# Delta-rule attention with two mixtures of experts: the blocks' inverse in one read per pair, the crossing of halves in the second product, keys and queries issued by SyncE

## The edit

T16 and TT16 become one tile TK, filled by one transfer per pair of sets, in which both variants of one row lie together; no halves are crossed on the way. The first product takes 16 columns of the inverse instead of 32 and goes to one PSUM bank without crossing; its eviction masks it with a scalar per row and adds the unit matrix, so the second product gives W whole. The second product crosses the halves. W is then a copy on ScalarE, where before it was an addition on VectorE. All loads of keys and queries move from ScalarE's to SyncE's program, and the issue of the values stands later in ScalarE's slot. The rows of beta come in four transfers instead of eight.

```diff
                     for p in range(NPAIR):
                         for g in range(2):
                             h = g * NPAIR + p
                             for r in range(2):
                                 for j in range(2):
-                                    mm = pe.matmul(ET[quarter(r ^ g, j), g, p * C2:(p + 1) * C2], LP[quarter(r, j), b % RING, 0, h, C2 * j:C2 * j + C2],
-                                                   T16[quarter(r, j), b // 2 % 2, b % 2, h], start=True, stop=True)
+                                    mm = pe.matmul(ET[quarter(r, j), 0, h * 16:(h + 1) * 16], LP[quarter(r, j), b % RING, 0, h, C2 * j:C2 * j + C2],
+                                                   TK[quarter(r, j), b // 2 % 2, b % 2, h, 0, 0:16], start=True, stop=True)
...
-                                    mm = pe.matmul(ET[quarter(f, j), g, P + p * C2:P + (p + 1) * C2], EB[quarter(f, j), h], TT16[quarter(f, j), b // 2 % 2, b % 2, h],
-                                                   start=True, stop=True)
+                                    mm = pe.matmul(ET[quarter(r ^ g, j), g, P + p * C2:P + (p + 1) * C2], EB[quarter(r, j), h],
+                                                   TK[quarter(r, j), b // 2 % 2, b % 2, h, 1], start=True, stop=True)
...
ScalarE:
-            keys_in(0)
-            queries_in(0)
-            keys_in(1)
...
             for n in range(SLOTS):
                 a, b, c = stages(n)
                 if n % 2 == 0 and n // 2 + 1 < CHUNKS:
-                    keys_in(n // 2 + 2)
                     square(n // 2 + 1)
-                if n % 2 == 1:
-                    values_in(n // 2 - 1)
...
                 if a is not None and a + 1 < NS:
                     mask_beta(a + 1)
+                if n % 2 == 1:
+                    values_in(n // 2 - 1)
+                if b is not None:
+                    act.wait_ge(pe_t, b + 1)
+                    act.copy(heads(W[:, b % 2]), pairs(ET[:, :, P:2 * P])).then_inc(ev_w, 1)
+                if a is not None and a + 1 < NS:
                     turned(a + 1)
-                    if a % 2 == 0:
-                        queries_in(a // 2 + 2)
...
VectorE:
                     dve.wait_ge(pe_e, b + 1)
-                    dve.tensor_tensor(heads(EB[:, :, :]), pairs(ET[:, :, 0:P]), bc(lvl[:, :].unsqueeze(1).unsqueeze(1), [P, 2, NPAIR, C2]), ALU.mult).then_inc(ev_e, 1)
+                    dve.scalar_tensor_tensor(EB[:, :, 0:16], ET[:, 0, 0:16 * H].rearrange("p (h n) -> p h n", h=H), lower[:, 0:1],
+                                             bc(unit32[:, 0:16].unsqueeze(1), [P, H, 16]), ALU.mult, ALU.add).then_inc(ev_e, 1)
...
-                if b is not None:
-                    dve.wait_ge(pe_t, b + 1)
-                    dve.tensor_tensor(heads(W[:, b % 2]), heads(TT16[:, b // 2 % 2, b % 2]), pairs(ET[:, :, P:2 * P]), ALU.add).then_inc(ev_w, 1)
...
SyncE:
+            def load_swapped(dst, src, m, arrived):
+                for f in range(2):
+                    for g in range(2):
+                        heads_in = src.rearrange("b (h g) t d -> g (b h) t d", g=2)[g, H * f:H * f + H, m * C:(m + 1) * C]
+                        sp.dma_start(dst[half(f ^ g)].rearrange("p x (h g) d -> p g (x h) d", g=2)[:, g, :, 0:D],
+                                      heads_in.rearrange("h p d -> p h d")).then_inc(arrived, 16)
+
+            def keys_in(m):
+                if m < CHUNKS:
+                    at_least(sp, pe_s, 2 * (m - K_RING) + 2)
+                    load_swapped(k_sb[:, m % K_RING], k, m, k_in[m % 2])
+
+            def queries_in(m):
+                if m < CHUNKS:
+                    at_least(sp, ev_tr, 4 * (m - 2) + 4)
+                    load_swapped(q_sb[:, m % 2], q, m, q_in[m % 2])
...
                 sp.wait_ge(inv_out, 32 * m + 32)
                 at_least(sp, ev_w, 2 * (m - 2) + 2)
-                whole = tinv_dram[m % 2].rearrange("(h g) i k c -> k (g i) h c", g=2 * NB)
-                sp.dma_start(T16[:, m % 2].rearrange("p x h c -> p (x h) c"), whole[0]).then_inc(t_in[m % 2], 16)
-                for x in range(2):
-                    even, odd = H * x, H * x + NPAIR
-                    sp.dma_start(TT16[:, m % 2, x, 0:NPAIR], whole[1, :, even:even + NPAIR]).then_inc(t_in[m % 2], 16)
-                    for f in range(2):
-                        sp.dma_start(TT16[half(f), m % 2, x, NPAIR:H], whole[1, half(1 - f), odd:odd + NPAIR]).then_inc(t_in[m % 2], 16)
...
+                sp.dma_start(TK[:, m % 2].rearrange("p x h k c -> p (x h) (k c)"),
+                             tinv_dram[m % 2].rearrange("(h g) i k c -> (g i) h (k c)", g=2 * NB)).then_inc(t_in[m % 2], 16)
+
+            keys_in(0)
...
+            queries_in(0)
+            keys_in(1)
+            queries_in(1)
...
             for m in range(CHUNKS):
                 rows_out(2 * m)
+                keys_in(m + 2)
                 rows_out(2 * m + 1)
                 diagonal_in(m)
+                queries_in(m + 2)
                 if m == 0:
                     sp.wait_ge(zero_out, 64)
                 else:
                     inverse_in(m - 1)
```

More of the change, by code:

```diff
@@ L83, in attention @@
         MB = sb("MB", [P, 2, H, 2, C])
-        T16 = sb("T16", [P, 2, 2, H, C2])
-        TT16 = sb("TT16", [P, 2, 2, H, C2])
+        TK = sb("TK", [P, 2, 2, H, 2, C2])
         EB = sb("EB", [P, H, C2])
@@ L92, in attention @@
         bet_row = sb("bet_row", [16, CHUNKS, 2, C])
-        bet = sb("bet", [P, CHUNKS, 2, H])
+        bet = sb("bet", [P, CHUNKS, 2, 2, NPAIR])
         sq = sb("sq", [P, 2 * H, D])
@@ L101, in attention @@
         mask = sb("mask", [P, C])
-        lvl = sb("lvl", [P, C2])
-        s_const, s_mz, zeroed, masks_in = sem("s_const"), sem("s_mz"), sem("zeroed"), sem("masks_in")
+        unit32 = sb("unit32", [P, C2])
+        lower = sb("lower", [P, 1])
+        s_const, s_mz, zeroed, masks_in, units_in = sem("s_const"), sem("s_mz"), sem("zeroed"), sem("masks_in"), sem("units_in")
         s_beta, s_bt, bet_rdy = sem("s_beta"), sem("s_bt"), sem("bet_rdy")
@@ L146, in _ @@
             pe.wait_ge(s_const, 1)
-            pe.wait_ge(s_beta, 128)
+            pe.wait_ge(s_beta, 64)
             for m in range(CHUNKS):
@@ L197, in _ @@
                 if b is not None:
-                    pe.wait_ge(t_in[b // 2 % 2], 112 * (b // 4 + 1))
+                    pe.wait_ge(t_in[b // 2 % 2], 16 * (b // 4 + 1))
                     at_least(pe, ev_w, b)
@@ L221, in _ @@
                             h = g * NPAIR + p
-                            for f in range(2):
+                            for r in range(2):
                                 for j in range(2):
-                                    mm = pe.matmul(ET[quarter(f, j), g, P + p * C2:P + (p + 1) * C2], EB[quarter(f, j), h], TT16[quarter(f, j), b // 2 % 2, b % 2, h],
-                                                   start=True, stop=True)
+                                    mm = pe.matmul(ET[quarter(r ^ g, j), g, P + p * C2:P + (p + 1) * C2], EB[quarter(r, j), h],
+                                                   TK[quarter(r, j), b // 2 % 2, b % 2, h, 1], start=True, stop=True)
                     mm.then_inc(pe_t, 1)
@@ L271, in mask_beta @@
                 for h in range(H):
-                    ins = act.activation(MB[:, s % 2, h, 0, :], mask[:, :], ACT.Copy, scale=bet[:, s // 2, s % 2, h:h + 1])
+                    ins = act.activation(MB[:, s % 2, h, 0, :], mask[:, :], ACT.Copy, scale=bet[:, s // 2, h // NPAIR, s % 2, h % NPAIR:h % NPAIR + 1])
                 ins.then_inc(mb_rdy, 1)
[L275 to L289, removed]
             def values_in(m):
@@ L303, in _ @@
             act.wait_ge(s_bt, 1)
-            act.copy(bet[:, :, :, :].rearrange("p c x h -> p (c x h)"), UY[:, 0, 0:CHUNKS * 2 * H]).then_inc(bet_rdy, 1)
+            act.copy(bet[:, :, :, :, :].rearrange("p c g x q -> p (c g x q)"), UY[:, 0, 0:CHUNKS * 2 * H]).then_inc(bet_rdy, 1)
             act.wait_ge(bet_rdy, 1)
@@ L310, in _ @@
             turned(0)
-            queries_in(1)
             for n in range(SLOTS):
@@ L383, in _ @@
                         dve.wait_ge(s_const, 3)
+                        dve.tensor_copy(EB[:, :, :], bc(unit32[:, :].unsqueeze(1), [P, H, C2])).then_inc(units_in, 1)
+                        dve.wait_ge(units_in, 1)
                     dve.wait_ge(pe_e, b + 1)
-                    dve.tensor_tensor(heads(EB[:, :, :]), pairs(ET[:, :, 0:P]), bc(lvl[:, :].unsqueeze(1).unsqueeze(1), [P, 2, NPAIR, C2]), ALU.mult).then_inc(ev_e, 1)
+                    dve.scalar_tensor_tensor(EB[:, :, 0:16], ET[:, 0, 0:16 * H].rearrange("p (h n) -> p h n", h=H), lower[:, 0:1],
+                                             bc(unit32[:, 0:16].unsqueeze(1), [P, H, 16]), ALU.mult, ALU.add).then_inc(ev_e, 1)
                 if c is not None:
@@ L395, in _ @@
                     dve.tensor_tensor(heads(UB[:, :, :]), pairs(UY[:, :, 0:ZC]),
```

(29 more changed lines are left out.)

## The computation

```python
k_n = k / (np.linalg.norm(k, axis=-1, keepdims=True) + 1e-06)
for t in range(S):
    kt, vt, bt = (k_n[:, :, t], v[:, :, t], beta[:, :, t, None])
    y[:, :, t] = np.einsum('bhd,bhde->bhe', q[:, :, t], state)
    v_old = np.einsum('bhde,bhd->bhe', state, kt)
    state = state + bt[:, :, :, None] * np.einsum('bhd,bhe->bhde', kt, vt - v_old)
...
x = _moe_ref(x=x, **moe_kwargs)
return _moe2_ref(x=x, **moe2_kwargs)
```

## Baseline

| | us |
|---|---|
| median of 3 runs (lowest to highest) | 857.13 (855.05 to 859.53) |
| the profiled execution: time, span | 857.5, 855.8 |
| PE, DVE, ACT, POOL busy in the span | 635.7, 208.0, 179.2, 189.2 |
| outputs of attention copied to x_rows, first to last start | 90.4 to 357.5 |

### One profiled run, no edit

One profiled execution on the slowest core, in us unless ns is written; L12 is line 12 of the kernel. 1 busy time (PEld: TensorE's weight loads), 2 busy tenths in 40 slices (PEclk: granted clock), 3 DMA queues, 4 the chain that ended last, 5 costly groups with the idle time before them and its releaser, 6 DMA issues. The chain is left out here.

```text
span 855.8 us, 26292 instructions
## 1 busy us (share of the span) xinstructions
PE 635.7 (74%) x11754; PEld 559.8 (65%) x11755; DVE 208.0 (24%) x426; ACT 179.2 (21%) x462; POOL 189.2 (22%) x492
## 2 busy tenths in 40 slices
PE   2445867677676766667800699999999999998964
PEld 2334756666665756655400699999999999995422
DVE  2323243434343332222320311000110011105203
ACT  3433233333233220002250200001000000003102
POOL 2055355324522544001064000000000000002740
PEclk9999657766668676557955899999999999999978
DMA  5579657665655545206534813040340412404886
GB/s 114 100 113 130 100 97 110 82 102 96 107 76 85 86 75 74 34 4 251 193 112 146 288 47 127 21 147 13 134 147 0 147 44 103 147 0 149 333 294 221
DMA packets 262913, 99.47 MB, mean 116 GB/s; under 512 B 232096, under 2 KB 255008, under 8 KB 262816
## 3 DMA queue, kind: packets, MB, share of 16 engines
q1 hardware_dynamic: 184864, 78.71, 34.6%
q10 hardware_dynamic: 75648, 14.16, 9.8%
q0 software_dynamic: 2304, 5.13, 1.7%
HBM read 77.65 MB, written 20.33 MB: 114 GB/s over the span
## 5 line engine op out<-in xcount | busy, mean ns | idle before, releaser
L830 PE MATMUL ebank<-xsT,wb 128*128 x768 | 144.9, 348 | 3.9 <-issue 3.9
L830 PEld LDWEIGHTS ebank<-xsT,wb 128*128 128x128 f32 x768 | 141.5, 191 | 5.4 <-issue 5.1
L838 PE MATMUL ebank<-hT,wb 128*128 128x216 f32 x768 | 142.8, 346 | 0.0
L838 PEld LDWEIGHTS ebank<-hT,wb 128*128 128x128 f32 x768 | 140.3, 190 | 0.0
L876 DVE TENSOR_SCALAR hT<-ebank 128x432 f32<-128x432 f32 x48 | 29.2, 607 | 249.0 <-PE ebank L830 249.0
L1183 POOL MEMSET own<- 128x8 f32 x1 | 0.1, 106 | 311.0 <-POOLq L753 311.0
L853 ACT COPY yT<-ebank 128x432 f32 x16 | 8.3, 520 | 234.3 <-PE ebank L838 234.3
L439 POOL TENSOR_TENSOR inv<-inv,tmp 128x15 f32<-128x15 f32 (+4 forms) x180 | 49.7, 276 | 14.1
L166 PE MATMUL apair<-ST,KQ 64*64 64x48 f32 x1536 | 41.1, 278 | 15.8 <-ACT x_rows L331 15.8
L438 POOL TENSOR_TENSOR tmp<-blk,inv 128x15 f32<-128x15 f32 (+4 forms) x180 | 47.5, 264 | 13.3
L272 ACT ACTIVATE MB<-mask,bet 128x64 f32<-128x64 f32 x192 | 48.3, 335 | 10.2 <-issue 6.6
(11 more groups left out here) (206 smaller groups left out, 796.3 us busy)
## 6 DMA issues: line engine op xcount, KB each, us to landing
wb<-in_moe_w SPq DMA_DIRECT2D x26, 1536.0 KB, 10.1
lt_rows<-LP SPq DMA_DIRECT2D x48, 128.0 KB, 3.2
x_rows<-in_moe_w SPq DMA_DIRECT2D x4, 1536.0 KB, 12.3
x_rows<-sorted_rows SPq DMA_DIRECT2D x4, 1155.0 KB, 9.7
k_sb<-in_k ACTq DMA_DIRECT2D x48, 96.0 KB, 3.4
q_sb<-in_q ACTq DMA_DIRECT2D x48, 96.0 KB, 3.3
v_sb<-in_v ACTq DMA_DIRECT2D x24, 192.0 KB, 4.4
out<-yT SPq DMA_DIRECT2D x12, 384.0 KB, 4.2
```

The lines of the kernel that those rows point to most:

```text
L830: mm = pe.matmul(bank[b][:, at:at + WIN], wb1[:, half, i, f * P:(f + 1) * P], xsT[:, i, bass.ds(col, WIN)], start=(i == 0), stop=(i == KT ...
L838: mm = pe.matmul(bank[HB + d // PER][:, d % PER * WIN:(d % PER + 1) * WIN], wb2[:, half, f, d * P:(d + 1) * P], hT[:, f, :], start=(f == 0 ...
```

## Measured

The kernel now needs 3.3% less time.

| | before | after |
|---|---|---|
| time, median (lowest to highest), us | 858.33 (855.05 to 861.27), 4 runs | 830.02 (826.68 to 832.43), 4 runs |
| profiled execution: time, span, us | 857.5, 855.8 | 826.7, 825.0 |

The ratio is 0.9668 with an interval of 0.9617 to 0.972: 28.3 us less by the medians. The profiled execution after is the lowest of its four, so its trace shows 30.8 us less.

What follows compares the result with a forecast made beforehand. Bound: the slot's chain of state products, VectorE, solve, state, with ScalarE in it twice. 26 us from even slots, 2 from eviction and W, 2 from the start, less 3 for later values: 27 off, 830 us, range 814 to 848.

Steps and rivals of the forecast that it cites:

- The even slot comes down to the odd one, 2.6 us: Attention, even slots: without ScalarE's loads of keys and queries, about 15.2 us should fall to the odd slot's 12.6 us.
- So ten slots give 26 us: Attention: the 2.6 us saved per even slot, taken ten times, gives 26 us.
- The start gives 2 us: At the start, where ScalarE issues twelve loads before its first square, moving them gives 2 us more.
- Values issued later cost 3 us: In odd slots, the values' later issue ahead of the W copy takes back about 3 us.
- the shorter eviction and W on ScalarE give 2 us: The shorter eviction of EB, and W leaving VectorE, give perhaps 2 us in all.
- SyncE has room, with 3 us to spare: On SyncE, the inverse goes out 2.7 us later; TK arrives about 198 us, needed near 201 us, some 3 us spare.
- what the prediction feared most: Keys and queries in SyncE's queue delay the inverse, TensorE waits, GpSimd starts late: 4 us more per pair, about 888 us.
- the 44 us that were named: Attention: SyncE's queue holding up the inverse costs 4 us more per pair over eleven pairs.

## Afterwards

### Why the prediction was right in its sum and wrong in its terms

The main cause of the 28 us is that ScalarE no longer issues the loads of keys and queries: with that alone, the kernel took 837.4 us against 858.6 us, 21 us of the gain. Most of it comes while the pipeline fills, from the start to the first copy of output rows to x_rows (in slot 6 of the loop). That copy came 17 us earlier (90.4 to 73.1 us), because the first square had stood behind twelve issues (start 11.6 us before, 6.4 us after) and because each even slot of the filling held eight more. The other 7 us come with the single read of the inverse: with the loads moved but the inverse still read by seven transfers the kernel's ratio to before was 0.977 (835.9 us against 854.4 us on that chip), where the whole change has 0.967, and TensorE waited 20.1 us for the inverse, where after the change it waits once for 3.0 us. The intervals of these two ratios overlap a little, so the size of this part is known only roughly; the waits show its cause.

- **The even slot comes down to the odd one, 2.6 us.** Right in mechanism and nearly in size: the six full even slots that held loads went from 15.7 to 12.7 us in the mean, and the state products' wait for the late output copy fell from 15.8 to 0.2 us.
- **So ten slots give 26 us.** This step failed. Four of the ten slots lie in the filling, so it put some 16 us into the full slots (7 to 22, in which all three stages run) and some 10 us into the filling. The full slots gave 8.9 us in the traces, and only 4.5 us in the kernel that differs by where the values are issued. The six even slots gave 18 us, somewhat more than forecast, but the eight odd slots grew by 1.1 us each, 9 us, and the sum had held them constant. TensorE's idle time in the full slots says the same: its waits for other engines fell from 22.6 to 1.5 us, and its gaps inside blocks, which wait for no engine, grew from 38.3 to 49.4 us.
- **The start gives 2 us.** This step failed the other way. With the 10 us of the four even slots the prediction had 12 us for the filling, and from the start to the first output copy it was 16.8 us. With the single read in place and the first two chunks' loads moved, the copy came 5.5 us earlier than with all loads on ScalarE, and with the rest moved another 6.4 us. The single read gave 4.9 us of the filling as long as the loads stayed on ScalarE and nothing once they were on SyncE, so this split depends on the order of the steps. The filling is mostly a serial chain, first square, masked products, blocks out and in, GpSimd's inverse, inverse out and in, first product of stage b. But not every issue is on it: the 48 loads that ScalarE issued before the first output copy took some 36 us, and moving them gave 17 us, about half.
- **Values issued later cost 3 us, the shorter eviction and W on ScalarE give 2 us.** Neither was found, and terms of this size could not have been: each ratio is known to about 0.5%, 4 us. With the values put back at the head of the slot the ratio was 0.9677 against 0.9668. A kernel with the new products and W on ScalarE, but seven reads, was no faster than one without them (0.9768 and 0.9742, overlapping).
- **SyncE has room, with 3 us to spare.** Right, and for the reason given: one read of some 4 us (4.3 us in the page after) in place of seven. TK lay ready about 6 us ahead of its product in the pair that the trace shows. The inverse itself went out 5.4 us later against the rows, not 2.7 us, since the queries' issues took 3.5 us and the diagonal's read waited longer for the rows. The condition is sharp: with seven reads, what the prediction feared most, TensorE waiting for the inverse behind SyncE's queue, is there in the trace (20.1 us of waits), though it cost some 1% of the time and not the 44 us that were named.

That the forecast of 830 us met 830.0 us is partly luck: some 7 us too many in the full slots, 4 us too few in the filling, and small terms that no run can confirm nearly cancelled.

What stays open is why the odd slots grew. The growth is inside a block of matmuls that waits for no other engine. The timeline of TensorE in an odd slot (13) before:
```profile
180.66 0.59 PE L224 MATMUL apair<-TT,EB 32*32 32x32 f32 x44
183.01 0.48 PE L224 MATMUL apair<-TT,EB 32*32 32x32 f32 x19 [1.77 <-issue]
```
and after:
```profile
158.10 0.62 PE L224 MATMUL apair<-TK,EB 32*32 32x32 f32 x44
161.86 0.37 PE L224 MATMUL apair<-TK,EB 32*32 32x32 f32 x19 [3.13 <-issue]
```
It stands behind the same matmul of the block in both, and is 1.4 us longer after. The place of the values did not change it, nor did an eighth of the bytes of keys and queries. In the kernels whose ScalarE still issues the loads in the full slots, such gaps of over 0.5 us add up to 1.8 to 2.1 us per odd slot, in those with the loads on SyncE to 2.3 to 3.6 us. That the gap is a pace of its own, which shows as other waits shrink, fits this, and so do the places of the gaps (last section), but it was not tested.

### What to carry to other kernels

Count what issuing a transfer costs the engine that issues it (here 0.7 us for each strided load of 96 KB) and give it to the engine whose program has time, but add up that engine's issues for one round first; it took one merged read to make the move pay in the full slots. Cost the filling of a deep pipeline as a chain of its own: here about half of the issue time that was taken out of it came back, while in the full slots much of what was saved only uncovered the next wait. And when one kind of slot speeds up, look at the other kind before multiplying.

### What the runs showed of the hardware

Issue time, not bytes, was SyncE's limit. One read of TK, 512 KB, took 0.36 us to issue and 4.3 us to land; seven reads of the same bytes took 6.6 us to issue. And with 40 of the 48 loads of queries cut to an eighth of their bytes (12 KB for 96 KB), the median issue took 0.60 us instead of 0.64 us, though these small loads landed in 2.3 us instead of 3.4 us. The Trainium skill, "DMA: Bandwidth & Descriptors", section "Issuing engines are not separate DMA queues", says that transfers run on the same 16 DMA engines whoever starts them, and that spreading the issues saves only the sequencer's time to start them, usually small beside the transfer. That it is the issuing engine's time that changes hands agrees with these runs: with only the loads moved, bytes and packets stayed as before (99.47 MB, 262,913 packets) and 21 us went. That this time is small does not hold here: a load of keys took 0.74 us to issue and 3.4 us to land, so the four loads of a chunk took 2.96 us of issues, nearly as long as one takes to land. The row of these loads before (KB each, median us to landing):
```profile
k_sb<-in_k ACTq DMA_DIRECT2D x48, 96.0 KB, 3.4
```

The gaps inside TensorE's blocks come at even distances. In slot 14 after, one stands after two matmuls of the first product and the next after 34 of the second:
```profile
169.60 0.21 PE L205 MATMUL apair<-TK,LP 32*32 32x16 f32 x2
171.16 0.68 PE L205 MATMUL apair<-TK,LP 32*32 32x16 f32 x60 [1.35 <-issue]
...
172.34 0.46 PE L224 MATMUL apair<-TK,EB 32*32 32x32 f32 x34
174.63 0.34 PE L224 MATMUL apair<-TK,EB 32*32 32x32 f32 x28 [1.83 <-issue]
```
Between them lie 62 + 32 + 34 = 128 matmuls, with their weight loads 256 instructions. The same holds throughout: by TensorE's matmuls counted from the start, the gaps of over 0.5 us in slots 7 to 22 (26 before, 27 after) stand about 127 matmuls apart, or a multiple of that, and 21 of those before stand behind the very same matmul as one after. So what the change altered is how long they are, 1.5 us in the mean before and 1.8 us after. The page's queue for instructions moved this (packets, MB, share of 16 engines):
```profile
q8 instruction: 82, 1.34, 0.7%
```
That is 16.3 KB a packet. The Trainium skill, "Runtime: NRT & Kernel Launch", section "Instruction fetch mechanics", says that an engine's instructions are refilled in blocks of 16 KiB, 256 instructions; the packet's size and the distance of the gaps agree. The same section calls the cost of crossing such a boundary mostly hidden. The gaps counted here were 0.6 to 3.2 us each in slots 7 to 22 after; if they are these refills, which no run isolated, then in blocks of small matmuls the cost is not hidden.
